# Split weights interleaved column by column, streamed operands moved by 128 bytes, in a convolution and two-layer MLP kernel

### What does this kernel compute?

```python
out = np.einsum('hk,bskhg->bshg', w, x_unf)      # x: (2, 4096, 192), 8 heads, 7 taps
h = x @ w_in                                     # (8192, 192) @ (192, 2048)
g = np.maximum(0.01 * h, h)
x = g @ w_out                                    # (8192, 2048) @ (2048, 192)
h = x @ w_in                                     # second MLP, weights of its own
g = np.where(h >= 1, h, np.where(h <= -1, 0.0, (h + 1) ** 2 / 4.0))
out = g @ w_out
```

### Which lines change?

The two parts of a weight, high and low, lay in two planes of an array; now the low part of each column lies right behind its high part. A matmul's stationary block of 128 columns is therefore read with a step of 8 bytes where it was 4. In w_out each pair of chunks has three blocks: the main columns of the first chunk, those of the second (each high and low alternating), and the edge columns of both chunks alternating, 64 high ones and then 64 low ones. ScalarE fills w_out with two casts for each piece where it was one. A filler of 128 bytes stands between the weights and the streamed operands (op_hi, op_lo, op_edge, op_top, g_hi, g_lo): before, both began on a multiple of 2048 bytes; now the weights do, and the streamed operands lie 128 bytes behind one.

```diff
-        w_main = [sb(f"w_main{l}", [P, 2, F], F32R) for l in (0, 1)]
-        w_edge = [sb(f"w_edge{l}", [P, 2, F], F32R) for l in (0, 1)]
-        w_out = [sb(f"w_out{l}", [P, CHUNKS, 2 * D], F32R) for l in (0, 1)]
+        w_main = [sb(f"w_main{l}", [P, F, 2], F32R) for l in (0, 1)]
+        w_edge = [sb(f"w_edge{l}", [P, F, 2], F32R) for l in (0, 1)]
+        w_out = [sb(f"w_out{l}", [P, PAIRS, 3, P, 2], F32R) for l in (0, 1)]
+        sb("between", [P, 128 // 4])
         op_hi = [[sb(f"op_hi{l}{b}", [P, T], F32R) for b in (0, 1)] for l in (0, 1)]
         op_lo = [[sb(f"op_lo{l}{b}", [P, T], F32R) for b in (0, 1)] for l in (0, 1)]
         op_edge = [[sb(f"op_edge{l}{b}", [P, T], F32R) for b in (0, 1)] for l in (0, 1)]
...
-            return (s, w_main[l][:, :, cols], w_edge[l][:, :, cols],
-                    s[:, 2 * PW:].rearrange("p (c d) -> p c d", d=D), w_out[l][:, q * PC:(q + 1) * PC])
+            return (s, w_main[l][:, cols, :], w_edge[l][:, cols, :],
+                    s[:, 2 * PW:].rearrange("p (c d) -> p c d", d=D), w_out[l][:, q])
...
-                nc.gpsimd.tensor_tensor(main[:, 1], s[:, 0:PW], main[:, 0].bitcast(F32), ALU.subtract)
+                nc.gpsimd.tensor_tensor(main[:, :, 1], s[:, 0:PW], main[:, :, 0].bitcast(F32), ALU.subtract)
                 pool.wait_ge(weights_hi, 3 * piece + 2)
-                nc.gpsimd.tensor_tensor(edge[:, 1], s[:, PW:2 * PW], edge[:, 0].bitcast(F32),
+                nc.gpsimd.tensor_tensor(edge[:, :, 1], s[:, PW:2 * PW], edge[:, :, 0].bitcast(F32),
                                         ALU.subtract).then_inc(weights_ready, 1)
                 pool.wait_ge(weights_hi, 3 * piece + 3)
-                nc.gpsimd.tensor_tensor(wo[:, :, 2 * P:], rows[:, :, 0:P], wo[:, :, 0:P].bitcast(F32), ALU.subtract)
-                nc.gpsimd.tensor_tensor(wo[:, :, D:2 * P], rows[:, :, P:D], wo[:, :, P:D].bitcast(F32),
-                                        ALU.subtract).then_inc(stage_used, 1)
+                nc.gpsimd.tensor_tensor(wo[:, 0:2, :, 1], rows[:, :, 0:P], wo[:, 0:2, :, 0].bitcast(F32), ALU.subtract)
+                nc.gpsimd.tensor_tensor(wo[:, 2, EDGE:P, :], rows[:, :, P:D].rearrange("p k c -> p c k"),
+                                        wo[:, 2, 0:EDGE, :].bitcast(F32), ALU.subtract).then_inc(stage_used, 1)
...
-                    nc.tensor.matmul(h[:], w_main[l][top, 0, cols], op_hi[l][b][top, :], start=True, stop=False)
+                    nc.tensor.matmul(h[:], w_main[l][top, cols, 0], op_hi[l][b][top, :], start=True, stop=False)
                 elif i == 1:
-                    nc.tensor.matmul(h[:], w_main[l][top, 0, cols], op_lo[l][b][top, :], start=False, stop=False)
+                    nc.tensor.matmul(h[:], w_main[l][top, cols, 0], op_lo[l][b][top, :], start=False, stop=False)
                 elif i == 2:
-                    nc.tensor.matmul(h[:], w_main[l][top, 1, cols], op_hi[l][b][top, :], start=False, stop=False)
+                    nc.tensor.matmul(h[:], w_main[l][top, cols, 1], op_hi[l][b][top, :], start=False, stop=False)
                 else:
-                    done = nc.tensor.matmul(h[:], w_edge[l][top, i - 3, cols], op_edge[l][b][top, :],
+                    done = nc.tensor.matmul(h[:], w_edge[l][top, cols, i - 3], op_edge[l][b][top, :],
                                             start=False, stop=False)
                 if i == last:
...
-                w, hi, lo = w_out[l][top, k], g_hi[k % SLOTS][top, :], g_lo[k % SLOTS][top, :]
+                w, hi, lo = w_out[l][top, k // 2], g_hi[k % SLOTS][top, :], g_lo[k % SLOTS][top, :]
...
-                    nc.tensor.matmul(edge[:], w[:, P:2 * P], hi, start=k == 0, stop=False)
+                    nc.tensor.matmul(edge[:], w[:, 2, :, k % 2], hi, start=k == 0, stop=False)
...
-                    nc.tensor.matmul(main[:], w[:, 0:P], hi, start=k == 0, stop=False)
+                    nc.tensor.matmul(main[:], w[:, k % 2, :, 0], hi, start=k == 0, stop=False)
                 elif i in (5, 8):
-                    nc.tensor.matmul(main[:], w[:, 2 * P:], hi, start=False, stop=False)
+                    nc.tensor.matmul(main[:], w[:, k % 2, :, 1], hi, start=False, stop=False)
...
-                nc.scalar.copy(main[:, 0], s[:, 0:PW]).then_inc(weights_hi, 1)
-                nc.scalar.copy(edge[:, 0], s[:, PW:2 * PW]).then_inc(weights_hi, 1)
-                nc.scalar.copy(wo[:, :, 0:D], rows).then_inc(weights_hi, 1)
+                nc.scalar.copy(main[:, :, 0], s[:, 0:PW]).then_inc(weights_hi, 1)
+                nc.scalar.copy(edge[:, :, 0], s[:, PW:2 * PW]).then_inc(weights_hi, 1)
+                nc.scalar.copy(wo[:, 0:2, :, 0], rows[:, :, 0:P])
+                nc.scalar.copy(wo[:, 2, 0:EDGE, :], rows[:, :, P:D].rearrange("p k c -> p c k")).then_inc(weights_hi, 1)
```

More of the change, by code:

```diff
@@ L67, in bass_conv_mlp_mlp @@
     PAIRS = CHUNKS // 2
-    assert B == 2 and EDGE == 64 and TILES % 2 == 0 and CHUNKS % SLOTS == 0
+    assert PC == 2 and B == 2 and EDGE == 64 and TILES % 2 == 0 and CHUNKS % SLOTS == 0
     x_rows = x.rearrange("b s d -> (b s) d").rearrange("(g r) d -> r g d", r=Q)
@@ L440, in bottom_first @@
                     pe.wait_ge(hidden_top_made, CHUNKS * n + c + 1)
-                    nc.tensor.matmul(h[:], w_main[l][bottom, 0, cols], op_hi[l][b][bottom, :], start=False, stop=False)
+                    nc.tensor.matmul(h[:], w_main[l][bottom, cols, 0], op_hi[l][b][bottom, :], start=False, stop=False)
                 elif i == 1:
-                    nc.tensor.matmul(h[:], w_main[l][bottom, 0, cols], op_lo[l][b][bottom, :], start=False, stop=False)
+                    nc.tensor.matmul(h[:], w_main[l][bottom, cols, 0], op_lo[l][b][bottom, :], start=False, stop=False)
                 elif i == 2:
-                    nc.tensor.matmul(h[:], w_main[l][bottom, 1, cols], op_hi[l][b][bottom, :], start=False, stop=False)
+                    nc.tensor.matmul(h[:], w_main[l][bottom, cols, 1], op_hi[l][b][bottom, :], start=False, stop=False)
                 elif i == 3:
@@ L449, in bottom_first @@
                         pe.wait_ge(op1_ready, 1)
-                    done = nc.tensor.matmul(h[:], w_edge[l][bottom, 0, cols], op_edge[l][b][bottom, :],
+                    done = nc.tensor.matmul(h[:], w_edge[l][bottom, cols, 0], op_edge[l][b][bottom, :],
                                             start=False, stop=last)
@@ L456, in bottom_first @@
                         pe.wait_ge((op1_top_ready, op2_top_ready)[l], t + 1)
-                    nc.tensor.matmul(h[:], w_edge[l][bottom, 1, cols], op_top[l][b][bottom, :],
+                    nc.tensor.matmul(h[:], w_edge[l][bottom, cols, 1], op_top[l][b][bottom, :],
                                      start=False, stop=True).then_inc(hidden_ready, 1)
@@ L483, in top_second @@
                     pe.wait_ge(g_hi_ready, CHUNKS * n + k + 1)
-                    nc.tensor.matmul(edge[:], w[:, P:2 * P], hi, start=k == 0, stop=False)
+                    nc.tensor.matmul(edge[:], w[:, 2, :, k % 2], hi, start=k == 0, stop=False)
                 elif i in (1, 3):
                     pe.wait_ge(g_lo_ready, CHUNKS * n + k + 1)
-                    done = nc.tensor.matmul(edge[:], w[:, P:2 * P], lo, start=False, stop=False)
+                    done = nc.tensor.matmul(edge[:], w[:, 2, :, k % 2], lo, start=False, stop=False)
                     if i == 3:
@@ L492, in top_second @@
                         pe.wait_ge(main_bottom_added, (PAIRS - 1) * n + c // 2)
-                    nc.tensor.matmul(main[:], w[:, 0:P], hi, start=k == 0, stop=False)
+                    nc.tensor.matmul(main[:], w[:, k % 2, :, 0], hi, start=k == 0, stop=False)
                 elif i in (5, 8):
-                    nc.tensor.matmul(main[:], w[:, 2 * P:], hi, start=False, stop=False)
+                    nc.tensor.matmul(main[:], w[:, k % 2, :, 1], hi, start=False, stop=False)
                 else:
-                    done = nc.tensor.matmul(main[:], w[:, 0:P], lo, start=False, stop=False)
+                    done = nc.tensor.matmul(main[:], w[:, k % 2, :, 0], lo, start=False, stop=False)
                     if i == 9:
@@ L507, in bottom_second @@
                 last = c == CHUNKS - 2
-                w, hi, lo = w_out[l][bottom, k], g_hi[k % SLOTS][bottom, :], g_lo[k % SLOTS][bottom, :]
+                w, hi, lo = w_out[l][bottom, k // 2], g_hi[k % SLOTS][bottom, :], g_lo[k % SLOTS][bottom, :]
                 edge, main = acc_edge[a], acc_main[a]
@@ L512, in bottom_second @@
                         pe.wait_ge(edge_top_added, PAIRS * n + c // 2 + 1)
-                    nc.tensor.matmul(edge[:], w[:, P:2 * P], hi, start=False, stop=False)
+                    nc.tensor.matmul(edge[:], w[:, 2, :, k % 2], hi, start=False, stop=False)
                 elif i in (1, 3):
-                    done = nc.tensor.matmul(edge[:], w[:, P:2 * P], lo, start=False, stop=last and i == 3)
```

(17 more changed lines are left out.)

### Where does the old version spend its time?

How to read it: one execution, slowest core, us unless ns; L and a number is a source line. 1 busy time by engine, 2 the same in 40 slices (tenths; PEclk the granted TensorE clock), 3 DMA queues, 4 the chain that set the end, 5 groups by cost and what they waited for, 6 DMA issues and landing times.

```text
span 1128.0 us, 25723 instructions
## 1 busy us (share of the span) xinstructions
PE 1116.7 (99%) x9754; PEld 921.9 (82%) x9754; DVE 896.7 (79%) x1511; ACT 798.2 (71%) x1472; POOL 50.0 (4%) x76
## 2 busy tenths in 40 slices
PE   7999999999999999999999999999999999999998
PEld 6788888888888888888888888888888888888886
DVE  7787887888777887788877888787787877888665
ACT  6778667586675867758577685866758667686785
POOL 5543000000000000000000000000000000000000
PEclk9999999999999999999999999999999999999999
DMA  6330010101001010010100101001010100100001
GB/s 143 98 81 2 11 20 1 30 2 23 7 1 31 1 30 1 1 30 1 29 1 6 25 1 29 1 12 19 1 29 1 24 8 1 29 1 15 1 1 28
DMA packets 114568, 21.98 MB, mean 19 GB/s; under 512 B 106256, under 2 KB 114448, under 8 KB 114448
## 3 DMA queue, kind: packets, MB, share of 16 engines
q1 hardware_dynamic: 111600, 19.61, 9.7%
q10 hardware_dynamic: 2848, 0.75, 0.4%
HBM read 14.05 MB, written 6.29 MB: 18 GB/s over the span
## 4 chain that ended last, share of the span: by engine, by line
PE 96%; DVE 2%; ACT 1%; DMA 1%; issue 0%; ACTq 0%
PE acc_main L521 9%; PE acc_main L525 9%; PE acc_main L523 9%; PE acc_edge L513 9%; PE acc_edge L515 9%; PE hidden L443 9%; PE hidden L441 9%; PE hidden L445 9%; PE hidden L450 9%; PE hidden L457 5%; PE hidden L429 1%; PE acc_edge L487 1%; PE acc_main L497 1%; PE acc_main L493 1%; PE acc_main L495 1%; PE hidden L423 1%
## 5 line engine op out<-in xcount | busy, mean ns | idle before, releaser
L694 ACT CAST g_hi<-g 128x512 fp32r<-128x512 f32 x510 | 299.2, 618 | 271.9 <-PE acc_main L525 202.2
L963 DVE TENSOR_TENSOR g_lo<-g,g_hi 128x512 fp32r<-128x512 f32 x510 | 334.7, 690 | 95.8 <-ACT g_hi L694 91.2
L957 DVE SCALAR_TENSOR_TENSOR g<-hidden,pre 128x512 f32<-128x512 f32 x256 | 176.6, 690 | 105.2 <-ACT pre L682 102.3
L429 PE MATMUL hidden<-op_edge,w_edge 64*128 64x512 f32 x768 | 255.7, 386 | 0.0
L423 PE MATMUL hidden<-op_hi,w_main 64*128 64x512 f32 x512 | 198.0, 387 | 3.3 <-DVE g L952 1.8
L441 PE MATMUL hidden<-op_hi,w_main 64*128 64x512 f32 x512 | 198.2, 387 | 0.0
L445 PE MATMUL hidden<-op_hi,w_main 64*128 64x512 f32 x512 | 197.9, 386 | 0.0
L425 PE MATMUL hidden<-op_lo,w_main 64*128 64x512 f32 x512 | 197.8, 386 | 0.0
L443 PE MATMUL hidden<-op_lo,w_main 64*128 64x512 f32 x512 | 197.7, 386 | 0.0
L450 PE MATMUL hidden<-op_edge,w_edge 64*128 64x512 f32 x512 | 197.7, 386 | 0.0
L427 PE MATMUL hidden<-op_hi,w_main 64*128 64x512 f32 x512 | 197.7, 386 | 0.0
(11 more groups left out here) (128 smaller groups left out, 2775.0 us busy)
## 6 DMA issues: line engine op xcount, KB each, us to landing
x_in<-in_x_dram SPq DMA_DIRECT2D x67, 64.0 KB, 2.2
out_dram<-y_main SPq DMA_DIRECT2D x62, 64.0 KB, 1.8
stage<-in_moe_w_out_dram SPq DMA_DIRECT2D x15, 192.0 KB, 2.7
x_in_edge<-in_x_dram SPq DMA_DIRECT2D x66, 32.0 KB, 2.0
out_dram<-y_edge SPq DMA_DIRECT2D x32, 64.0 KB, 1.8
stage<-in_moe_w_in_dram SPq DMA_DIRECT2D x15, 128.0 KB, 2.4
stage<-in_moe_w_in_dram SPq DMA_DIRECT2D x30, 64.0 KB, 2.4
stage<-in_moe_w_out_dram ACTq DMA_DIRECT2D x1, 192.0 KB, 4.5
```

What stands on the lines that cost most here:

```text
L429: done = nc.tensor.matmul(h[:], w_edge[l][top, i - 3, cols], op_edge[l][b][top, :], start=False, stop=False)
L694: nc.scalar.copy(hi_of(n, c)[:], g[c % SLOTS][:]).then_inc(g_hi_ready, 1)
L963: nc.vector.tensor_tensor(lo_of(n, c)[:], g[c % SLOTS][:], hi_of(n, c)[:].bitcast(F32), ALU.subtract).then_inc(g_lo_ready, 1)
```

### How long did it take before?

| | |
|---|---|
| time, median of 3 runs | 1129.92 us (1129.71 to 1130.29) |
| the profiled execution's own time | 1129.76 us |
| its span | 1128.0 us |
| TensorE matmul (PE) busy | 1116.7 us, 99%, 9754 instructions |
| TensorE weight load (PEld) busy | 921.9 us, 82%, 9754 instructions |
| VectorE (DVE) busy | 896.7 us, 79% |
| ScalarE (ACT) busy | 798.2 us, 71% |
| GpSimd (POOL) busy | 50.0 us, 4% |
| chain of waits, share by engine | PE 96%, DVE 2%, ACT 1%, DMA 1% |
| mean granted TensorE clock | 0.999 of full speed |

### Faster or slower?

Slower: a run takes 2.1% more time than it did.

The changed kernel takes 1153.16 us (median; 1152.81 to 1154.51), the kernel before 1129.87 us. The ratio is 1.0208, with a 95% interval of 1.019 to 1.0225: it is slower by 23.3 us. The profiled execution has a span of 1151.4 us; TensorE is busy 99% of it, at a mean granted clock of 0.999.

A forecast was written before the change was run, and what follows sets the result against it. The prediction took TensorE, busy all the time between 300 and 600 us, to bound the kernel; 1130 - 32 (shorter slots) + 1 (preparation) = 1099 us, range 1074 to 1196 us.

The forecast's parts named there:

- The step that failed: TensorE's slots: half of 13.1 ns blamed on colliding weight and streamed-operand reads would go, 6.5 ns a slot, 32 us gained.
- The other side, as named: TensorE's weight loads: rows over twice the bytes double colliding reads, 26.2 ns a slot, not 13.1; 1194 us; slower 0.32.
- The preparation: ScalarE's extra cast per weight piece and step-of-two writes, GpSimd's too, delay the first op_hi: 1 us added, nothing later.

### Why was the prediction wrong?

**What happened.** The whole loss of 23.3 us is a longer slot of TensorE. Two half-height matmuls of 512 columns started every 226.67 ns before and start every 231.43 ns after; 4.76 ns times 4864 slots are 23.2 us. Each part of the change lengthens the slot by itself, and the two do not add up:

| weights | 128 bytes between weights and streamed operands | mean distance of starts | time |
|---|---|---|---|
| step 4 bytes | no (before) | 226.67 ns, constant | 1129.9 us |
| step 8 bytes | no | 233.33 ns, constant | 1162.2 us |
| step 4 bytes | yes | 232.38 ns, pattern of 7 | 1156.1 us |
| step 8 bytes | yes (after) | 231.43 ns, pattern of 7 | 1153.2 us |
| step 4 bytes | no, both moved by 128 | 226.67 ns | 1130.8 us |

**The main cause.** The new places of weights and streamed operands take TensorE off its slot of 544 cycles, and either part of the change does so alone. With the operands aligned, reading the weights with a step of 8 bytes costs 32.3 us (560 cycles for a slot, not 544). The 128 bytes cost 26.3 us by themselves, and give back 9.0 us when the weights are read with that step: 1162.2 to 1153.2 us. The placement of the kernel before, contiguous weights at a distance of a multiple of 512 bytes from the streamed operand, gives the shortest mean slot of all that were tried.

**The step that failed.** The forecast took the 13.1 ns of a slot above 512 columns (13.3 ns by the distances of starts) for reads of weights that collide with reads of the streamed operand, and let the new placement take away half: a term of -6.5 ns, or -32 us. The step of 8 bytes stood in this sum at nothing. Measured, the term is +4.76 ns, +23.2 us. The step by itself added 6.67 ns; the 128 bytes by themselves added 5.71 ns, and took away 1.90 ns only where the weights were read with the step of 8. That the distance matters was right: moving only the streamed operands by 128 bytes changed the slot by 5.7 ns, and moving both changed nothing. But the sign was a guess. In the trace of before every slot of 300 to 900 us has 544 cycles; no placement with a shorter mean slot was known, and so there was nothing to size a gain from.

The amount read is not the measure either. With one weight read 128 times the slot grew to 231.1 ns (1149.9 us), with 64 columns of weights in the place of 128 it grew to 230.0 ns (1144.6 us), and with a step of 16 bytes it was 235.0 ns (1167.0 us), where proportion to the bytes that a row of weights spans wanted 240.5 ns. In these three kernels the jobs from the fourth on were changed, and each ran once. No run had a mean slot below 544 cycles, so what the 32 cycles of the kernel before are is not known.

**The other side, as named.** The way to a slower kernel was that a row of weights spread over twice the bytes doubles the extra, 13.1 to 26.2 ns, 1194 us. The direction was right. The size was not: the step by itself added 6.67 ns, and the 128 bytes took 1.9 ns off that.

The Trainium skill, "Advanced Engine Details and Errata", section SBUF Cachelines, asks for at least two accesses to a line of 16 bytes, and names a penalty where each access goes to another line. A step of 8 bytes has two accesses to a line. The measurement differs: with the operands aligned it cost 6.67 ns for each slot over contiguous weights, and the step of 16 bytes, with one access to a line, cost only 1.67 ns more. The Trainium skill, "SBUF — State Buffer", section Who interferes with whom, gives TensorE two independent read ports, one for the streamed operand and one for the weights. Here the distance between the two changed the slot from 226.67 to 232.38 ns, so in this kernel the two are not independent in time.

**The preparation.** The forecast added 1 us at the start. ScalarE's casts of a piece took 426 + 422 + 420 + 320 = 1588 ns in the place of 403 + 403 + 510 = 1316 ns, but the first matmul that needed them started at 13.51 us, before at 13.46 us. With contiguous weights and everything moved by 128 bytes it started at 14.12 us, so one execution differs from another by more than that. The term was small and of no weight.

**What stays open.** Why the slot depends on the distance, and why patterns of three, four, six or seven slots arise, was not shown. The patterns look as if the length of a slot depended on the phase in which it starts, so that it either settles to a constant or goes round; no run tested this, but three things in the traces fit it.

- One placement can have several slot lengths. The kernel before has pauses of TensorE near 112 and 115 us. Between them its slots go 229, 234, 236, 228, 231, 232 ns, and the two halves start 29 to 39 ns apart; from 118 us on the halves start 3 or 4 ns apart and every slot is 226 or 227 ns again. These are two slots of that stretch, a top and a bottom half each:

```profile
113.08 0.39 PE L429 MATMUL hidden<-op_edge,w_edge 64*128 64x512 f32 x1
113.12 0.39 PE L523 MATMUL acc_main<-g_hi,w_out 64*128 64x512 f32 x1
113.32 0.39 PE L429 MATMUL hidden<-op_edge,w_edge 64*128 64x512 f32 x1
113.35 0.39 PE L525 MATMUL acc_main<-g_lo,w_out 64*128 64x512 f32 x1
```

- The kernel with the 128 bytes alone alternates between 229 and 238 ns (mean 233.33 ns) up to a pause near 117 us, and goes through its pattern of seven (mean 232.38 ns) from there on.
- One round of each pattern takes a whole multiple of 16 cycles: 544 and 560 for the constant slots, 3 x 554.67 = 1664 with one weight read 128 times, 4 x 564 = 2256 with the step of 16 bytes, 6 x 552 = 3312 with 64 columns, and for the two patterns of seven 7 x 555.43 = 3888 (after) and 7 x 557.72 = 3904 (128 bytes alone).

How far the two halves start apart is not the whole of it: in the kernel after it is 3 or 4 ns, as before, and the slots are unequal all the same. With the step of 16 bytes it was 16 or 17 ns, and 29 to 38 ns with one weight read 128 times.

That the distance, and not the place of the streamed operand, counts was shown for the step of 4 bytes and for 128 bytes alone; no kernel moved the weights alone or used another distance. For the 128 bytes alone 5.71 ns times 4864 slots would be 27.8 us and 26.3 us were measured. Most of the rest lies in the first 120 us, where TensorE pauses now and then: the distances above an even slot add up to 5.0 us in the kernel before, and to 3.7 us with the 128 bytes.

### What carries over to other kernels?

Where TensorE starts matmuls back to back, measure the distance between starts to the nanosecond, and look whether it is constant: one such number, times the count of slots, explains a change of 2% that no wait shows. In this kernel's aligned placement a contiguous stationary operand was the best; with 128 bytes between, the interleaved one was faster (1153.2 us against 1156.1 us). So treat the step of the stationary operand together with its distance in SBUF from the streamed operand as parameters to be measured; a filler of 128 bytes moved this kernel by 2.4%. Do not add up such effects from single trials: here 32.3 us and 26.3 us together made 23.3 us.

### What did the runs show of the hardware?

- A load of weights that is shorter or reads less can make the matmuls slower: with 64 columns in the place of 128, and with one weight in the place of 128, a slot was 3.3 and 4.4 ns longer.
- The slots went on alike (226 or 227 ns for 600 us) while VectorE was busy 81% and ScalarE 71% of the time, so whether those engines worked or not left no mark of a nanosecond on the slot.
- The granted clock fell in the first 20 us of some executions and not of others. In the kernel after TensorE was busy 0.49 us of the stretch from 12 to 14 us; the clock was then 0.79, 0.50 (the level of 1.2 GHz) and 0.85. The kernel before had as much idle time (busy 0.54 us) and kept its clock. It costs little: at 30 us the kernel after was about 0.7 us behind, of which the longer slots make 0.3 us. The longer slot does not come from it: with everything moved by 128 bytes the clock fell too (0.55 from 16 to 18 us, 0.60 from 18 to 20 us), and the slot from 300 us on was that of the kernel before. The stretches of the kernel after:

```profile
12.00:14.00 2.00, 0.49 (x2) 0.31 (x2) 1.31 (x3) 1.95 (x7) 2.00 (x4) 1.00 0.50 89
14.00:16.00 2.00, 2.00 (x10) 1.62 (x10) 1.89 (x5) 1.94 (x7) 2.00 (x4) 0.79 0.36 108
16.00:18.00 2.00, 2.00 (x13) 1.89 (x12) 1.93 (x3) 0.42 (x2) 2.00 (x4) 0.50 0.64 189
18.00:20.00 2.00, 2.00 (x15) 1.62 (x13) 1.55 (x4) 0.96 (x3) 0.61 (x2) 0.85 0.63 184
```

and of the kernel before:

```profile
12.00:14.00 2.00, 0.54 (x3) 0.29 (x2) 1.31 (x2) 1.95 (x6) 2.00 (x4) 1.00 0.69 125
...
16.00:18.00 2.00, 2.00 (x19) 1.64 (x15) 1.93 (x3) 0.88 (x2) 2.00 (x4) 1.00 0.72 192
```
